# One attention, two feed-forward layers, one core: the attention of two blocks is worked together, the down sums lie on two banks, and the prologue is reordered

### What is the reference?

```python
def _attn_ref(q, k, v, alpha):            # (4, 8, 768, 48) each
    for t in range(S):
        state = alpha[:, :, t, :, None] * state + np.einsum('bhd,bhe->bhde', k[:, :, t], v[:, :, t])
        y[:, :, t] = np.einsum('bhd,bhde->bhe', q[:, :, t], state)
...
    x = np.ascontiguousarray(attn_out.transpose(0, 2, 1, 3)).reshape(B * S, H * D)   # 3072 x 384
    # layer 1: 384 -> 2048 -> 384
    h = x @ w_in
    g = np.where(h >= 1, h, np.where(h <= -1, 0.0, (h + 1) ** 2 / 4.0))
    x = g @ w_out
    # layer 2: 384 -> 2048 -> 384, weights of its own
    h = x @ w_in
    g = np.maximum(0.01 * h, h)
    return g @ w_out
```

### What was edited?

- Blocks n and n + 1 of a part are worked together: `turn` of both after `up` of step 4 of the part before, `scores` of both before `up` of step 5, `kv` and `mix` of both before `up` of step 7. So from block 2 on a part has three places with attention where it had six.
- The banks for this come from the down sums: their three groups of 256 columns, which stood each at the head of a bank of `acc`, lie side by side on the first two banks, and the third bank of `acc` is a fourth one for the attention.
- The loads, scans, products, masks and state sums on the other engines take new places in their queues to match.
- Prologue: `kv(0)` comes ahead of `turn(1)`; eight transposes of the identity stand before `turn(1)`; `mix(0)` and `mix(1)` come ahead of `kv(1)`; block 1's product with q is shared out to GpSimd (two pairs) and VectorE (two pairs); the work of block 2 leaves the prologue, and one weight split takes its place on VectorE.
- ScalarE: the last `hi_step` of layer 1, which stood ahead of layer 2, goes behind the second copy of the first period, and the activation that warms the table goes between that period's first two copies.

The diff, cut to its core:

```diff
@@ -224,8 +225,21 @@
         def bank(n, j):
             return acc[:, j, :] if n == 1 else att[:, j, :]
 
-        def before(n):
-            return n - 1 if n > 2 else 0
+        spare = [att[:, 0, :], att[:, 1, :], att[:, 2, :], acc[:, 2, :]]
+        down_out = acc.rearrange("p k t -> p (k t)")[:, 0:KD * PT]
+
+        def turn_bank(n):
+            return bank(n, 2) if n < 2 else spare[2 + n % 2]
+
+        def score_bank(n, hd):
+            return bank(n, hd) if n < 2 else spare[2 * (n % 2) + hd]
+
+        def kv_bank(n):
+            at = (n % 2) * PAIRS * HEADW if n >= 2 else 0
+            return (bank(n, 2) if n < 2 else spare[0])[:, at:at + PAIRS * HEADW]
+
+        def mix_bank(n):
+            return bank(n, 0) if n < 2 else spare[1 + n % 2]
 
         def raw_part(m):
             return raw[:, m % RAWS, :]
...
@@ -395,8 +410,9 @@
             def gain_step(n):
                 pool.wait_ge(g_scanned, n + 1)
                 pool.wait_ge(q_loaded[n % 2], 16 * (n // 2 + 1))
-                nc.gpsimd.tensor_tensor(by_pair(q_in(n)), by_pair(q_in(n)), by_pair(g_t[:, 0:SPAN])[:, :, 1:RUN],
-                                        ALU.mult).then_inc(qg_ready, 1)
+                pairs = slice(0, 2 if n == 1 else PAIRS)
+                nc.gpsimd.tensor_tensor(by_pair(q_in(n))[:, pairs], by_pair(q_in(n))[:, pairs],
+                                        by_pair(g_t[:, 0:SPAN])[:, pairs, 1:RUN], ALU.mult).then_inc(qg_ready, 1)
 
             def decay_step(n):
                 pool.wait_ge(h_scanned, n + 1)
@@ -449,15 +465,17 @@
             gain_step(1)
             split_lo(piece(WI, 0))
             split_lo(piece(WI, 1))
-            gain_step(2)
             for G in range(LAYER):
-                n = G // 4 + 2
-                if n + 1 < BLOCKS:
-                    if G % 4 == 1 and n + 1 >= B:
+                part, j = divmod(G, STEPS)
+                n = 2 * part + 2
+                if n < BLOCKS:
+                    if j == 0 and n >= B:
+                        decay_step(n)
+                    if j == 1:
+                        gain_step(n)
+                    if j == 3 and n >= B:
                         decay_step(n + 1)
-                    if G == 4:
-                        gain_step(n)
-                    if G % 4 == 2 and G > 2:
+                    if j == 4:
                         gain_step(n + 1)
                 if G < STEPS:
                     split_lo(piece(WO, G))
...
                 act.wait_ge(down_done, STEPS * (part + 1))
                 if part >= 2:
                     act.wait_ge(x2_stored[part % 2], 16 * (part // 2))
-                nc.scalar.activation(o_sb[:, part % 2, :, :], acc[:, :, 0:PT], ACT.Copy).then_inc(out_copied, 1)
+                nc.scalar.activation(o_sb[:, part % 2].rearrange("p k t -> p (k t)"), down_out,
+                                     ACT.Copy).then_inc(out_copied, 1)
 
             def comb_hi_step(i):
                 source = raw2[:, i % 2, :].rearrange("p (a b) -> p a b", a=6)
@@ -595,10 +614,14 @@
                 nc.scalar.activation(partial[:, 0], acc_x, ACT.Copy).then_inc(p1_copied, 1)
                 if p:
                     gb_hi_step(p - 1)
+                else:
+                    nc.scalar.activation(warm[:, 1:2], half_bias, ACT.Lrelu, alpha=0.01)
                 act.wait_ge(u2_done, p + 1)
                 if p:
                     act.wait_ge(h12_ready, p)
                 nc.scalar.activation(partial[:, 1], acc_x, ACT.Copy).then_inc(u2_copied, 1)
+                if p == 0:
+                    hi_step(LAYER - 1)
                 if j == 2 and u:
                     final_step(u - 1)
                 act.wait_ge(h11_ready, p + 1)
@@ -630,26 +653,28 @@
             act.wait_ge(pool_consts, 5)
             k_step(0)
             split_hi(act, 0)
+            first_state_step(0)
             k_step(1)
             split_hi(act, 1)
-            first_state_step(0)
             x_step(0)
-            first_state_step(1)
             x_step(1)
             split_hi(act, 2)
+            first_state_step(1)
 
             for G in range(LAYER):
                 part, j = divmod(G, STEPS)
-                n = G // 4 + 2
+                n = 2 * part + 2
                 if G:
                     hi_step(G - 1)
-                if G % 4 == 3 and n < BLOCKS:
+                if j == 7 and n < BLOCKS:
                     x_step(n)
+                    x_step(n + 1)
                 if j == 2 and part:
                     out_step(part - 1)
+                if j == 4 and n < LAST:
+                    k_step(n)
+                    k_step(n + 1)
                 v_step(G)
-                if G == 1 or G % 4 == 0 and 2 < n < LAST:
-                    k_step(n)
                 if G < 6:
                     split_hi(act, 3 + 2 * G)
                     split_hi(act, 4 + 2 * G)
@@ -659,8 +684,6 @@
                     comb_hi_step((G - 11) // 4)
                 if LAYER - 6 <= G < LAYER - 3:
                     x_mixed_step(0, G - (LAYER - 6))
-            nc.scalar.activation(warm[:, 1:2], half_bias, ACT.Lrelu, alpha=0.01)
-            hi_step(LAYER - 1)
             for p in range(PERIODS):
                 period(p)
             g12_step(PERIODS - 1)
...
+                nc.vector.tensor_tensor(by_pair(q_in(1))[:, pairs], by_pair(q_in(1))[:, pairs],
+                                        by_pair(g_t[:, 0:SPAN])[:, pairs, 1:RUN], ALU.mult).then_inc(second_gain, 1)
+
             def mask_step(n):
                 dve.wait_ge(scored, n + 1)
                 if n >= 2:
                     dve.wait_ge(y_done, n - 1)
...
@@ -903,47 +932,45 @@
             scan_h(1)
             scan_g(1)
             kh_step(1)
+            dve.wait_ge(g_scanned, 2)
+            second_gain_step()
             dve.wait_ge(pool_consts, 5)
             mask_step(0)
             mask_step(1)
             x_step(0)
             x_step(1)
-            scan_h(2)
-            scan_g(2)
-            kh_step(2)
+            split_lo(piece(WI, 2))
 
             for G in range(LAYER):
-                n = G // 4 + 2
-                if G % 4 == 0:
-                    if G == 4:
+                part, j = divmod(G, STEPS)
+                n = 2 * part + 2
+                if n < BLOCKS:
+                    if j == 0:
+                        scan_h(n)
+                    if j == 1:
+                        scan_g(n)
+                    if j == 2:
                         kh_step(n)
-                    gate_step(G)
-                    if 2 < n and n + 1 < BLOCKS:
+                    if j == 3:
                         scan_h(n + 1)
-                if G % 4 == 1:
-                    if 2 < n < BLOCKS:
+                    if j == 4:
+                        kh_step(n + 1)
+                    if j == 5:
                         mask_step(n)
-                    gate_step(G)
-                    if 2 < n and n + 1 < BLOCKS:
+                    if j == 7:
+                        x_step(n)
+                        x_step(n + 1)
+                gate_step(G)
+                if G < 5:
+                    split_lo(piece(WI, G + 3))
+                if n < BLOCKS:
+                    if j == 3:
                         scan_g(n + 1)
-                if G % 4 == 2:
-                    if G == 2:
-                        mask_step(n)
-                    gate_step(G)
-                    if G == 2:
-                        scan_h(n + 1)
-                    elif n + 1 < BLOCKS:
-                        kh_step(n + 1)
-                if G % 4 == 3:
-                    if n < LAST:
+                    if j == 5:
+                        mask_step(n + 1)
+                    if j == 7 and n < LAST:
                         add_step(n)
-                    if n < BLOCKS:
-                        x_step(n)
-                    gate_step(G)
-                    if G == 3:
-                        scan_g(n + 1)
-                if G < 6:
-                    split_lo(piece(WI, G + 2))
+                        add_step(n + 1)
                 if G % 4 == 2 and 10 <= G < 10 + 4 * PIECES:
                     sum_step((G - 10) // 4)
                 if LAYER - 7 <= G < LAYER - 5:
@@ -986,9 +1013,9 @@
                 hi = weight_part(True, WO, j).rearrange("p (k m) -> p k m", k=2)
                 lo = weight_part(False, WO, j).rearrange("p (k m) -> p k m", k=2)
                 for n, (wt, g) in enumerate(((hi, g_hi), (hi, g_lo), (lo, g_hi))):
-                    last = nc.tensor.matmul(acc[:, o, 0:PT], wt[:, sub, o * P:(o + 1) * P],
+                    last = nc.tensor.matmul(down_out[:, o * PT:(o + 1) * PT], wt[:, sub, o * P:(o + 1) * P],
                                             g[:, G % GB, sub * PT:(sub + 1) * PT],
-                                            start=(j == 0 and sub == 0 and n == 0),
+                                            start=(j == 0 and sub == 0 and n == 0 and o != 1),
```

(123 more changed lines are left out.)

### What did one profiled run look like?

How to read it: one execution, slowest core, us unless ns; L and a number is a source line. 1 busy time by engine, 2 the same in 40 slices (tenths; PEclk the granted TensorE clock), 3 DMA queues, 4 the chain that set the end, 5 groups by cost and what they waited for, 6 DMA issues and landing times.

```text
span 868.7 us, 21868 instructions
## 1 busy us (share of the span) xinstructions
PE 851.7 (98%) x9000; PEld 836.9 (96%) x9000; DVE 607.4 (70%) x1010; ACT 434.5 (50%) x790; POOL 291.8 (34%) x263
## 2 busy tenths in 40 slices
PE   7799999999999999999999999999999999999998
PEld 6799999999999999999999999999999999999997
DVE  6976666666676666665543558788788777787865
ACT  3544333433434333333233467667666676676664
POOL 4874555555555555555342420000000000000000
PEclk9999999999999999999999999999999999999999
DMA  8633344434344444433131695554554555544531
GB/s 300 202 107 93 122 141 133 142 122 142 124 167 146 163 140 157 140 106 122 38 128 38 200 420 218 200 201 164 201 198 162 172 188 196 198 164 165 200 110 37
DMA packets 33507, 138.31 MB, mean 159 GB/s; under 512 B 3712, under 2 KB 3840, under 8 KB 24192
## 3 DMA queue, kind: packets, MB, share of 16 engines
q1 hardware_dynamic: 25200, 70.59, 23.3%
q0 software_dynamic: 8064, 66.06, 21.5%
q10 hardware_dynamic: 144, 0.26, 0.1%
HBM read 108.59 MB, written 28.31 MB: 158 GB/s over the span
## 4 chain that ended last, share of the span: by engine, by line
PE 94%; DVE 3%; issue 1%; DMA 1%; ACT 0%; POOL 0%; SPq 0%; DVEq 0%
PE hid L978 22%; PE acc L989 22%; PE att L1018 21%; PE acc L1018 11%; PE hid L1018 9%; PE att L1170 4%; PE att L1146 3%; PE att L1157 1%; PE att L1133 1%; DVE w L749 1%; DVE att_all L682 1%; DMA att_all<-alpha_dram 1%; DVE hid L739 0%; DVE att_all L695 0%; DVE att_all L701 0%
## 5 line engine op out<-in xcount | busy, mean ns | idle before, releaser
L414 POOL TENSOR_TENSOR g_all<-act_all,g_all 128x512 fp32r<-128x512 f32 x96 | 146.8, 1529 | 217.3 <-ACT g_all L494 217.3
L978 PE MATMUL hid<-x_all,w 128*128 128x256 f32 x1728 | 217.0, 279 | 2.3 <-DVE x_all L732 1.3
L989 PE MATMUL acc<-g_all,w 128*128 128x256 f32 x1728 | 215.8, 278 | 0.0
L978 PEld LDWEIGHTS hid<-x_all,w 128*128 128x128 f32 x1728 | 203.7, 188 | 9.6 <-issue 6.9
L989 PEld LDWEIGHTS acc<-g_all,w 128*128 128x128 f32 x1728 | 205.4, 189 | 0.0
L739 DVE TENSOR_TENSOR hid<-hid,act_all 128x512 f32<-128x512 f32 x96 | 67.1, 699 | 151.5 <-ACT act_all L487 151.5
L1018 PE MATMUL att<-xm_all,wi_ab 128*128 128x256 f32 x1056 | 145.8, 276 | 1.1 <-ACT partial L595 1.1
L487 ACT ACTIVATE act_all<-hid,half_bias 128x512 f32<-128x512 f32 x96 | 66.1, 689 | 155.6 <-PE hid L978 155.6
L1018 PEld LDWEIGHTS att<-xm_all,wi_ab 128*128 128x128 f32 x1056 | 131.5, 188 | 1.3 <-ACT partial L595 1.3
L494 ACT ACTIVATE g_all<-act_all 128x512 fp32r<-128x512 f32 x96 | 60.6, 631 | 105.4 <-DVE act_all L744 105.3
L549 ACT ACTIVATE g_in_all<-g_in_all 128x256 f32<-128x256 f32 x144 | 60.2, 418 | 82.9 <-DVE g_in_all L892 54.1
(11 more groups left out here) (106 smaller groups left out, 1133.3 us busy)
## 6 DMA issues: line engine op xcount, KB each, us to landing
wi_ab<-mixed_weights POOLq DMA_DIRECT2D x32, 1152.0 KB, 5.5
mixed_weights<-raw_all SPq DMA_DIRECT2D x16, 1152.0 KB, 6.1
wi_c<-mixed_weights POOLq DMA_DIRECT2D x16, 1152.0 KB, 5.5
raw_all<-w_dram SPq DMA_DIRECT2D x32, 384.0 KB, 6.0
att_all<-alpha_dram SPq DMA_DIRECT2D x24, 258.5 KB, 3.0
att_all<-k_dram SPq DMA_DIRECT2D x24, 256.0 KB, 2.6
att_all<-q_dram SPq DMA_DIRECT2D x24, 256.0 KB, 3.9
att_all<-v_dram SPq DMA_DIRECT2D x24, 256.0 KB, 4.3
```

Source lines behind the costliest of these rows:

```text
L414: nc.gpsimd.tensor_tensor(g_lo[:, G % GB, :], g_f[:, G % 2, :], g_hi[:, G % GB, :].bitcast(F32), ALU.subtract).then_inc(g_lo_ready, 1)
L978: last = nc.tensor.matmul(hid[:, G % 2, sub * PT:(sub + 1) * PT], wt[:, f, sub * P:(sub + 1) * P], x[:, part % 2, f, :], start=(f == 0 and ...
L989: last = nc.tensor.matmul(acc[:, o, 0:PT], wt[:, sub, o * P:(o + 1) * P], g[:, G % GB, sub * PT:(sub + 1) * PT], start=(j == 0 and sub == ...
```

### How fast was the old version?

| What | Value |
|---|---|
| median of two runs | 870.9 us |
| profiled execution | 870.4 us, span 868.7 us |
| TensorE matmul busy | 851.7 us, 98% |
| VectorE busy | 607.4 us, 70% |
| ScalarE busy | 434.5 us, 50% |
| GpSimd busy | 291.8 us, 34% |
| chain that ended last: share of TensorE | 94% |
| granted TensorE clock, mean | 0.996 |

### What happened to the run time?

Slower: a run takes 1.7% more time than it did.

The changed kernel takes 886.09 us (median of 11 runs) against 870.99 us for the kernel before (median of 10): a ratio of 1.0174, with a 95% interval of 1.0163 to 1.0184. The prediction was 864.5 us, with 868.5 us as the top of its range. The profiled execution took 887.6 us, with a span of 885.9 us.

The account below looks back on a forecast made before the run. The prediction took TensorE to set the time where the change acts. Its terms, attention in pairs, start and head of layer 2, summed as 870.9 - 5.0 - 0.4 - 1.0 = 864.5 us, range 860.5 to 868.5 us.

Parts of the forecast that it names:

- The failed step: Layer 1's steps with attention: matmuls, products and bytes stay as they are, so nothing beyond the 5 us saved shrinks.
- The first matmul time in the sum: Layer 1 on TensorE: an up or down of 18 matmuls takes 2.04 us, following the one before without a gap.
- Fewer insertions: Blocks 4 to 23, ten pairs: dropped slow first ups save about 4.2 us, turns and pieces 0.8 us, 5 us in all.
- The start: Prologue and start of layer 1: k product wait stays near 4 us; halved GpSimd product gives about 1 us, 0.4 net.
- The head of layer 2: Start of layer 2: the 1.1 us wait for ScalarE's copy goes, counted as 1.0 us saved.
- The forecast's way to a slower kernel: TensorE waits 0.8 us for VectorE in each of ten parts, start wait grows 2 us: 874.5 us; over 2% slower: 0.01.

### Why was the prediction wrong, and what made the kernel slower?

**The main cause.** The changed order on TensorE leaves its stream of weight loads and matmuls, which is nearly all of its work, at a slower pace, 117.8 ns for a matmul of 256 columns and not 113.3 ns, at the same granted clock of 1.00 (its level of 2.4 GHz). The pace is settled where the stream is taken up again after small matmuls or a wait, and it held until the next such place. Behind the last mix, the attention's last step, the changed kernel has none, so all of the rest, about 3,520 matmuls, ran slow: 3,520 x 4.44 ns = 15.6 us. With four transposes put behind that mix, and nothing else changed on TensorE, the kernel took 871.26 us and not 886.09; with one transpose 870.64 us; with the four transposes ahead of the small matmuls of every part, 894.27 us. With `kv` and `mix` of each block by themselves and not in pairs, all else of the change kept and no transposes added, it took 869.83 us.

**The failed step: "The matmuls, the products and the bytes stay as they are, so nothing else in these steps shrinks".** Neither would it grow, the sum took for granted. All products were left as they were, and yet 1,872 of them in the steps with attention, and all of the 3,520 behind it, took 4.44 ns longer each: 8.3 us + 15.6 us = 23.9 us. The first matmul time in the sum, 2.04 us for 18, was taken for a constant of the kernel. It was a reading of one of two paces, and the kernel before had shown both: before its first 60 us were over, an up took 2.12 us in places, at the same granted clock of 1.00.

**Fewer insertions: right, and undersized.** The attention of two blocks worked together was to save 5.0 us. From the starts in the two traces, taken from the last matmul of the stream before an insertion to the fourth behind it, less four of the stream's own gaps: two single turns cost 0.92 us and a pair 0.90; two scores 2.61 us and a pair 2.20; two times kv and mix 4.64 us and a pair 4.28. Over blocks 4 to 23 that is 8.0 us less, of which a new wait of 1.0 us for VectorE's k product takes some back: 7.0 us net, hidden under 8.3 us of slower matmuls. That is why the stage from the eighth up of layer 1 to the last mix, which should have shrunk by 5 us, took 405.95 us against 404.64.

**The start: the wait was foreseen, its effect not fully.** Predicted was that TensorE's wait for VectorE's product with k stays near 4 us, and that the start gains 0.4 us in all. The first up did come 2.0 us earlier, at 17.04 us. The wait was 5.3 us, and it now stands ahead of the scores, kv and mix of both blocks, where before block 2's were done already; two waits for GpSimd's split of 2.8 us in all are new. The eighth up (step 7) came at 60.00 us and not 58.28: 1.7 us lost, so this term was off by 2.1 us.

**The head of layer 2: right.** Predicted was 1.0 us for the wait on ScalarE's copy. The wait is gone from the profile, and with the four transposes behind the last mix, which put the pace right, layer 2 took 369.52 us against 370.98: 1.5 us.

**The sum.** From the profiled execution of the kernel before, 870.4 - 7.0 + 1.7 - 1.5 + 23.9 = 887.5 us, against 887.6 us measured in the changed kernel's. The forecast's way to a slower kernel was a wait of 0.8 us for VectorE in each of ten parts; there was one such wait, and what made it slower is no wait at all. That the kernel still ended within 2% of the one before, to which the forecast gave a chance of 0.95, is luck: it did so on the other side, and by a term that the sum did not have.

**What would be left with the pace put right.** Not all 23.9 us are to be had: with the transposes behind every pair of mixes the kernel took 875.46 us. The faster stream reaches the turns before VectorE has the second block's k product, and waits of up to 1.3 us a part appear that the slow pace had covered.

**A page beside it.** The Trainium skill, page "TensorE: Matmul & The Clock Gate", section "Back-to-back issue gap", gives N / 2.4 + 2.5 ns for an isolated matmul, and says that in a stream of load and matmul pairs both operations set the spacing. An estimate from its formula is 109.2 ns for 256 columns. Both paces of these traces lie above it, at 113.3 and 117.8 ns; no run here separates the loads' part in them from the matmuls'.

**What stays open.** Why a pair of mixes leaves the stream slow ten times of eleven in the changed kernel, five of eleven with transposes ahead of it, and single mixes only once in 44 times (22 in the kernel before, 22 with the changed kernel's pairs taken apart), was not settled. The traces show an order in it, though. Four of them have the changed kernel's pairs: its own, and those with one or four transposes put in only behind the last mix or one step later. In these the stream is taken up 42 times directly behind a pair of mixes. It was slow there 35 times, each time after a fast stretch ahead of the pair, and fast 7 times, each time after a slow one. So in this order of work the pace behind a pair was always the other one than ahead of it. With four transposes ahead of each pair that no longer held, and with four behind each pair the stream was fast all eleven times. What in the engine carries this over was not tested; that it is the distance in nanoseconds between the starts of loads and matmuls would be a guess.

### What carries over to other kernels?

Where TensorE is busy all the time, check the start-to-start time of one repeated group of matmuls in every stage, behind each kind of insertion, in both traces, before looking at waits: a shift of 4% shows in no wait and in no busy share (98% in both). The place ahead of the longest stretch counts most, and the pace ahead of an insertion is worth noting too. If a long stream follows small or differently shaped matmuls and goes at the slower of two paces, try one cheap full-size transpose between them, or another order of the small ones; here 0.1 us of added work gave 15.4 us back. And a wait that a slow engine has covered comes back when that engine is made faster.

### What did the runs show of the hardware that was not expected?

- A stream of 128 x 128 weight loads and 256-column matmuls went at one of two paces at a granted clock of 1.00: 113.3 and 117.8 ns. One matmul shows as 276 or 281 ns. The slow one held for 3,500 matmuls on end in the changed kernel, through all accumulations and banks of layer 2, while the other engines did different work.
- The pace behind a pair of mixes was the other one than ahead of it in 42 places of 42, in the four traces with the changed kernel's pairs and no transpose beside them.
- In the slow pace each weight load starts 114 to 115 ns ahead of the matmul of the same number in the trace, in the fast one 110 ns; one slow load in three takes about 192 ns and not 188, as the query of one line shows (min/median/max ns), first of the changed kernel, then of the one with transposes behind the last mix:

```profile
L1045 PEld LDWEIGHTS att<-xm_all,wi_ab x293: 187/188/192, 600.2 to 700.0; 128*128 128x128 f32 x147
L1045 PE MATMUL att<-xm_all,wi_ab x292: 281/281/281, 600.3 to 700.0; 128*128 128x256 f32 x146
```

```profile
L1049 PE MATMUL att<-xm_all,wi_ab x282: 276/276/276, 599.9 to 693.3; 128*128 128x256 f32 x141
L1049 PEld LDWEIGHTS att<-xm_all,wi_ab x281: 187/188/188, 599.9 to 693.2; 128*128 128x128 f32 x141
```
